# Increments of a linear-attention state as three matmuls of 32 stationary columns instead of one of 96

### What is the reference?

```python
for t in range(S):                       # B, H, S, D = 4, 8, 768, 48
    new_re = ar * S_re - ai * S_im
    new_im = ar * S_im + ai * S_re
    kv = np.einsum('bhd,bhe->bhde', k[:, :, t], v[:, :, t])
    S_re, S_im = (new_re + kv, new_im)
    y[:, :, t] = np.einsum('bhd,bhde->bhe', q[:, :, t], S_re)
...
h = x @ w_in                             # 3072 x 384 @ 384 x 2048
g = np.where(h > 0.0, h, np.exp(np.minimum(h, 0.0)) - 1.0)
x = g @ w_out
h = np.maximum(np.maximum(x @ w1, x @ w2), x @ w3)   # 384 x 768 each
return h @ w_out2
```

### What was edited?

Each head's increment is made by three matmuls of 32 stationary columns. Each writes 32 partitions of the bank, which are three of the four column groups of TensorE; each reads the same 64 or 48 columns of v. The number of stationary columns in all stays the same; the matmuls of one chunk step go from 8 to 24.

```diff
@@
     SUB = T // P
+    QUAD = 32
@@
                 for h in range(H):
                     cols = slice(h // 2 * DP, h // 2 * DP + DS) if h % 2 == 0 else slice(h // 2 * DP + DS, h // 2 * DP + DP)
-                    last = mm(dst[0:D2, cols], kr[:, h, :], values(e)[:, cols], True, True)
+                    for i in range(D2 // QUAD):
+                        rows = slice(QUAD * i, QUAD * (i + 1))
+                        last = mm(dst[rows, cols], kr[:, h, rows], values(e)[:, cols], True, True)
                 last.then_inc(done, 1)
```

### What does the profiler show before the change?

The page is one execution under the profiler, slowest core; times in us unless marked ns, Lnnn a source line. Parts: engine busy times, 40 slices in busy tenths (PEclk is TensorE's granted clock), DMA queues, the critical chain, the costliest instruction groups (busy, mean ns, idle before and its releaser), DMA issues.

```text
span 880.2 us, 15935 instructions
## 1 busy us (share of the span) xinstructions
PE 808.8 (92%) x5800; PEld 734.4 (83%) x5800; DVE 599.6 (68%) x982; ACT 573.8 (65%) x982; POOL 349.8 (40%) x304
## 2 busy tenths in 40 slices
PE   0168989899999999999999999998799999999998
PEld 0167989888888888888887888887799999999998
DVE  6688895947575757575757432988887677677671
ACT  7778877686868687877777634666645545545541
POOL 1055634534343434434343422333770450450450
PEclk9988999999999999999999999999999999999999
DMA  8675252535252625262526234014001101101001
GB/s 307 158 217 150 75 180 79 182 95 180 85 153 75 199 74 165 74 201 73 166 73 219 74 93 144 1 55 143 1 1 64 45 1 64 45 1 55 1 1 54
DMA packets 77310, 88.55 MB, mean 101 GB/s; under 512 B 15920, under 2 KB 60592, under 8 KB 77104
## 3 DMA queue, kind: packets, MB, share of 16 engines
q1 hardware_dynamic: 77232, 87.53, 32.4%
HBM read 59.13 MB, written 28.39 MB: 99 GB/s over the span
## 4 chain that ended last, share of the span: by engine, by line
PE 77%; ACT 10%; DVE 5%; issue 4%; DMA 2%; SPq 1%; POOL 1%; ACTq 0%; DVEq 0%; POOLq 0%
PE bank L1727 76%; ACT t L899 4%; ACT ge L899 1%; DMA ai<-in_a_im 1%; PE bank L1742 1%; DVE t L1198 1%; DMA vv<-in_v 1%; ACT gh L899 1%; DVE t L1201 1%; ACT tm L899 1%; DVE sc L1201 1%; ACT sn L899 1%; DVE qp L1201 0%; SPq L732 0%; DVE st L1201 0%
## 5 line engine op out<-in xcount | busy, mean ns | idle before, releaser
L788 POOL TENSOR_TENSOR gl<-ge,gh 128x512 fp32r<-128x512 f32 x96 | 134.4, 1403 | 254.4 <-ACT gh L899 254.4
L1727 PE MATMUL bank<-gh,woh 128*128 128x512 f32 (+1 forms) x336 | 124.8, 371 | 2.2 <-POOL gl L788 2.2
L1727 PE MATMUL bank<-xh,wih 128*128 128x512 f32 (+1 forms) x336 | 123.9, 369 | 2.2 <-DVE xl L1201 1.3
L1198 DVE SCALAR_TENSOR_TENSOR ge<-ge,bank 128x512 f32<-128x512 f32 x96 | 65.8, 686 | 86.8 <-ACT ge L899 86.1
L1727 PE MATMUL bank<-xl,wih 128*128 128x512 f32 (+1 forms) x336 | 121.4, 361 | 0.0
L1727 PE MATMUL bank<-xh,wil 128*128 128x512 f32 (+1 forms) x336 | 121.3, 361 | 0.0
L1727 PE MATMUL bank<-gh,wol 128*128 128x512 f32 (+1 forms) x336 | 120.9, 360 | 0.0
L1727 PE MATMUL bank<-gl,woh 128*128 128x512 f32 (+1 forms) x336 | 120.9, 360 | 0.0
L899 ACT ACTIVATE ge<-bank 128x512 f32<-128x512 f32 x96 | 56.9, 592 | 82.6 <-PE bank L1727 79.4
L899 ACT ACTIVATE t<-t 128x768 f32<-128x768 f32 (+1 forms) x117 | 91.7, 790 | 10.7 <-DVE t L1201 3.2
L899 ACT ACTIVATE tm<-bank 128x384 f32<-128x384 f32 x120 | 55.5, 493 | 62.6 <-DVE had L1201 31.4
(11 more groups left out here) (120 smaller groups left out, 1964.0 us busy)
## 6 DMA issues: line engine op xcount, KB each, us to landing
q_cols<-qp SPq DMA_DIRECT2D x24, 384.0 KB, 2.8
k_cols<-kp SPq DMA_DIRECT2D x24, 384.0 KB, 3.2
qt<-q_cols SPq DMA_DIRECT2D x24, 384.0 KB, 4.1
kt<-k_cols SPq DMA_DIRECT2D x24, 384.0 KB, 3.5
vv<-in_v SPq DMA_DIRECT2D x12, 448.0 KB, 5.4
qd<-in_q SPq DMA_DIRECT2D x12, 384.0 KB, 5.5
kd<-in_k SPq DMA_DIRECT2D x12, 384.0 KB, 6.2
x_cols<-x2s SPq DMA_DIRECT2D x6, 768.0 KB, 5.2
```

What stands on the lines that cost most here:

```text
L788: return nc.gpsimd.tensor_tensor(dst, whole, high.bitcast(f32), ALU.subtract)
L1198: return nc.vector.scalar_tensor_tensor(out=dst, in0=a, scalar=s, in1=b, op0=op0, op1=op1)
L1727: return nc.tensor.matmul(dst, lhsT, rhs, start=start, stop=stop, skip_group_check=onto)
```

### How fast was the old version?

| | |
|---|---|
| median of 3 runs | 880.8 us (880.4 to 881.24) |
| the profiled execution | 881.97 us, span 880.2 us |
| PE busy (matmul) | 808.8 us, 92%, 5800 records |
| PEld busy (weight load) | 734.4 us, 83% |
| DVE / ACT / POOL busy | 599.6 / 573.8 / 349.8 us |
| mean granted TensorE clock | 0.988 |
| records of the increments | 320, first at 50.2 us, last at 456.5 us |

### Faster or slower?

The kernel needs nearly the same time, 0.25% less.

The changed kernel took 879.74 us (median of 20 runs, 878.3 to 883.66) against 882.52 us for the kernel before, timed beside it (20 runs, 880.4 to 885.16). The ratio is 0.9975, 95% interval 0.9964 to 0.9985: 2.2 us faster, between 1.3 and 3.2 (the two medians alone lie 2.8 us apart). 879.74 us lies in the predicted range, but on the other side of no change; the forecast started from 880.8 us, the median of three runs, where the kernel before took 882.52 us in these twenty.

What follows compares the result with a forecast made beforehand. The prediction took TensorE to bound the stretch, with increments bound by weight loads. Each of 20 increments would cost 0.04 us more, 0.02 us of it drain: 0.8 us more, or 881.6 us, range 874 to 884.5.

Steps and rivals of the forecast that it cites:

- That TensorE bounds the stretch: Stretch with the increments: a microsecond saved or added shows in the end nearly whole, at least for 16 increments.
- That the pace would be 27.5 ns a record: Increment after the change: 48 records bound by weight loads at the output matmuls' pitch, 1.32 us in all.
- The term of +0.02 us an increment: Increment's own records: 1.32 us at the output matmuls' pitch, 0.02 us more than before the change.
- That the way out of the groups costs 0.02 us an increment: Drain before the next full matmul: 0.02 us of the outputs' 0.11 us, given shorter streams.
- The way to the other side: Increment: loads into different groups overlap, moving columns set some 0.8 us; 20 x 0.5 us give 871 us; faster: chance 0.24.
- its main term: Increment's records at the outputs' load-bound pitch: 0.02 us more each, so slower.

### Why the kernel became faster and not slower

**The main cause.** A head's increment with 96 stationary and 64 or 48 moving columns was paced by its weight load, and the three pieces of 32 columns are not. One matmul a head took 1.30 us for eight heads, and still 1.30 us with only 32 moving columns. The three pieces take 0.92 us, and 0.64 us with 32 moving columns; put group by group, eight in a row in one column group, they take 2.14 us. So the three groups load and stream at once, each over its 448 moving columns. By the starts of its records a group needs 56 ns for one of 64 columns and 43 ns for one of 48, 0.79 us for the eight heads; the rest of the 0.92 us is the first loads and the way out. Of the 0.38 us saved, 0.28 us are left between the full matmuls (128 x 128, of the feed-forward layer) on either side, in each of the last twelve increments.

**That TensorE bounds the stretch, so that what an increment gives shows in the end: right for the last twelve increments, wrong for the first eight.** With the pieces only in the last twelve (chunk steps from 8 on) the kernel was 2.9 us faster (ratio 0.9967), and its steady stretch, from the transposes of k of step 8 to those of step 19, was as short as with the whole change (235.45 us against 237.88 before). With them only in the first eight the time was the same within noise (0.9996). In the first 186 us TensorE waits for DVE and ACT. The forecast had set aside four at most.

**That the pace would be 27.5 ns a record: the step that failed.** The forecast took the pace from the output matmuls, which have 32 stationary columns too and start eight records in 0.22 us, and read it as the price of loading 32 columns, one load behind the other. It agreed with the other rows, 0.83 to 0.86 ns a stationary column. But the outputs have 128 moving columns in each of four groups at once, and at the pace of the increment's records (0.8 ns a moving column and 4 ns more, two records a matmul) a round of them needs 0.21 us: nearly the same number. Two limits coincided in those rows, and they could not tell which was the real one. Measured, the 48 records start 19 ns apart on average, 0.92 us instead of 1.32. A load of 32 columns does take 28 ns in its own group, but three of them into three groups start 7 ns apart and overlap. The term of +0.02 us an increment should have been -0.38.

**That the way out of the groups costs 0.02 us an increment: too little, and the way in was left at nothing.** The entry costs 0.08 us (0.31 us between starts instead of 0.23), since the first weight load no longer begins under the full matmul ahead of it. The first distance between full matmuls behind the increment is 0.02 us longer (0.34 us for 0.32), and part of the 0.92 us is the way out itself. Pieces of 64 and 32 columns in turn, which change the width at every matmul, took 3.74 us an increment and the kernel 926.8 us: some 0.14 us a change.

**The way to the other side, that moving columns set the pace and loads overlap, with 20 x 0.5 = 10 us less: right in the mechanism, wrong in the size.** It had a chance of 0.24. An increment gives 0.28 us and not 0.5, twelve of them count in full and not twenty, and 0.6 us is given back at the starts of three token tiles, where TensorE now arrives 0.2 us before ACT has copied the last tile's result: 0.64 at the end of the first eight, 3.24 from the last twelve, less 0.6, is about 3.3 us in the two profiles. Over the repeated runs it is 2.2 us (1.3 to 3.2), and the start of the kernel varies by more than that: from one profile to the next of the same changed kernel the fifth chunk step's increment began at 128.1 or at 130.8 us.

**Where the forecast had luck.** The measured time fell into its range although the sign of its main term was wrong, because the increments are so small a part of the kernel that even the full gain of 0.28 us in all twenty would have been 5.6 us, or 875.2 us.

**What stays open.** How much of the 4.7 us, lost with the one-matmul form directly behind the outputs, is due to the longer wait for the copy of the rotated k (3.5 us more in the first 200 us). Also why the first eight increments together give between nothing and 1.3 us: in the two profiles of the kernel with the pieces there alone and of the kernel before, one wait was 0.6 us longer, but the start varies by more.

**The best version measured** has the three pieces directly behind the output matmuls, which are in column groups already: 878.76 and 878.06 us in two timings, 0.9959 and 0.9956 of the kernel before, with upper bounds of 0.9973 and 0.9969. Against the change alone (0.9975 and 0.9972) it is lower both times, with overlapping intervals; its steady stretch is 2.4 us shorter in both traces. There TensorE waits 0.77 us for ACT's copy at three of the four tile starts, and 0.95 to 0.99 us at the first.

### What carries over to other kernels?

In f32, as here, a matmul with more stationary than moving columns (96 and 64 or 48) was paced by its load: 85 ns a record whatever was moving. Cut into pieces of 32 columns that go to different column groups in turn, it was paced by its moving columns. By the same reasoning, which was not tried, nothing is won where there are as many moving columns as stationary ones, since a matmul pays 1.7 to 1.8 ns for each stationary column (two loads) and as much for each moving one (twice 56 ns for 64). Keep all pieces of one width, alternate the groups, and put them beside other work in the same width, since each change cost around 0.1 us here. Before a pace is carried over from one group of rows to another, work out every limit that gives this pace, and when two coincide, give both outcomes a real chance.

### What did the runs show of the hardware?

Column groups of one width load and stream side by side with all 128 rows in use: 24 matmuls in 0.92 us in turn, 2.14 us group by group; three loads start 7 ns apart in three groups, where a second load of 32 columns in the same group starts 28 ns behind the first, and one of 64 columns 55 ns. A change of width costs more than expected: some 0.14 us a matmul where widths of 64 and 32 alternate, and 0.08 us from full matmuls into groups, where the next weights are not loaded ahead. Leaving the groups for full matmuls cost 0.33 us to the first start behind the outputs (252.12 to 252.45 us), where their own pace is 0.22 us. The distance to the second start is 0.33 us too instead of 0.23, but that is no price of the groups: behind the one-matmul increment, which uses none, it was 0.32 us (259.24 to 259.56).
